# Squared-ReLU attention feeding a gated convolution layer: z's tiles moved by 64 bytes, first pair handled tile by tile, and a tail order written out

## The chip, the cores and the metric

The kernel runs on one NeuronCore of a Trainium2 chip. The metric is the time of one execution on the device, in microseconds, as the median over several executions. A core has TensorE (matmuls, results in PSUM), VectorE, ScalarE, GpSimd, and SyncE, which here only issues DMAs. Each engine runs its own instructions in order, and they wait for each other by semaphores.

## The reference

Batch 4, sequence 3136, model width 256, 64 columns of z, hidden width 1024, all float32:

```python
scores = (1.0 / S) * np.matmul(z, z.transpose(0, 2, 1))
attn = np.maximum(scores, 0.0) ** 2
x = u * np.matmul(attn, v)
h = np.maximum(x @ w_in, 0.0)
conv_out[s] = sum(conv_w[k] * h[s + k - 1] for k in range(3))   # zero at both ends of a sequence
out = (h * sigmoid(conv_out)) @ w_out
```

## The kernel before, in words

Every product is made of three matmuls in a rounded float32 format: an operand is split into a high part (ScalarE rounds it) and a low part (VectorE or GpSimd subtracts), and high x high, low x high and high x low are added in PSUM.

The queries are cut into 28 blocks n, seven in each batch: 448 columns in the first three batches and 512, 512, 512, 448, 448, 448, 256 in the last. The keys of a batch are 25 tiles of 128, in 13 pairs p (the last pair, LAST = 12, has one tile). z has 64 rows, so the two tiles of a pair e = 0, 1 use the upper and lower half of TensorE side by side; AV (attend), the up and the down projection are also cut into upper and lower half matmuls that run beside each other. Two matmuls of 64 rows side by side are called a pair of matmuls below.

A step (n, p) is, on TensorE: attend(n, p, False), the first half of attn x v for pair p; middle, a piece of the up or down projection of the block before; the scores of the pair three further on (AHEAD = 3); attend(n, p, True), the second half; end. ScalarE takes the scores out (relu_scores, L602), rounds attn of the pair two further on (round_attn, L611), then what feed lists for the block before (rounding, gate, first tap, relu_h), then rounds pieces of z, v and w (round_piece, L589). VectorE squares (multiply, L751), splits attn (split_attn, L772), makes the other two taps (convolve L797, convolve_last L805), the gated product (apply_gate, L811) and its split (split_gated, L818). What feed does in which step stands in the tables USUAL and NARROW (block 26).

z, v and w come in pieces of 512 columns through a ring of six buffers raw; FIRST_AT gives the order and the step in which each is rounded. In batch 0 GpSimd splits all pieces but the first (split_piece, L926); the counting semaphores piece_rounded and piece_split tell how many are done, and SyncE reloads a buffer by them. The moving operands attn, x and g are made by shifted(), which puts them SHIFT = 16 words, 64 bytes, behind a 256-byte line; z_mv, the moving operand of the scores, is allocated at the line.

PSUM has four pairs of banks: ps_s (scores), ps_av, ps_h (up projection), ps_y (down projection). Scores use ps_s, but for (0,1) in ps_h, (0,2) and (1,3) in ps_y. So scores (n, p) wait until VectorE has squared pair p - 1 of the same bank pair.

At the start TensorE runs seven pairs of blank matmuls (BLANKS, L386), the scores of pairs 0 to 2, three more pairs of blanks, and then AV of (0,0), which waits until both tiles of the pair are rounded (one instruction) and split (one instruction). ScalarE rounds z piece 0 and v piece 0 before it takes out the first scores.

At the end of a block VectorE multiplies AV's two banks with u (gate_by_u, L781; x_ready), ScalarE rounds x (L617), VectorE splits it (L787). AV of the next block waits for both products, the up projection for the split.

In the tail (after block 27's last AV) TensorE runs block 27's up projection, four pairs F of 256-column tiles at full array height (L505), with block 26's down pairs 2 and 3 in between and behind (L521), and then block 27's down pairs 0 to 3. ScalarE and VectorE run a loop over steps t: feed for block 26 and the entries of ALONE for block 27. Down of a pair waits for gated_split and for the end of the pair before it (down_done). Results go to y_sb, which waits for the store of block 26 (y_stored), and out in two stores.

## Time and profile before

| | us |
|---|---|
| median of 3 runs | 1603.0 |
| lowest and highest | 1602.76, 1604.79 |
| profiled execution, its time | 1603.29 |
| profiled execution, span from first to last instruction | 1601.5 |
| TensorE matmuls busy | 1591.9 |
| VectorE busy | 1389.5 |
| ScalarE busy | 1168.8 |
| GpSimd busy | 36.9 |

The span is counted from the first instruction of the program to the last; the time has some 1.8 us around it. Busy times come from one profiled execution. An instruction's duration includes its start and drain, and the next one of the same engine can begin up to 0.1 us before the end of the one before. Idle time before an instruction is put down to whoever released it. PE is TensorE, PEld its weight load, DVE VectorE, ACT ScalarE, POOL GpSimd, SPq the issuing queue of SyncE.

### The profile page before, as it was taken

The page shows a single profiled execution, that of the slowest core. Times are in us where ns is not written, and L with a number is a line of the kernel's source. Part 1 is how long each engine was busy: PE and PEld are TensorE (multiplying, and loading weights), DVE is VectorE, ACT ScalarE, POOL GpSimd, SP SyncE. Part 2 cuts the span into 40 slices and gives each one's busy share as a digit, 9 for nine tenths or more (in the row PEclk, how much of TensorE's full clock was granted, in tenths as well). Part 3 has the DMA queues.
Part 4 walks back from the last instruction along what each step waited for, and adds up shares of the span by engine and source line. Part 5 has one row for each costly group of instructions (what it writes and reads, how often), then busy time and mean ns, then how long its engine had stood idle before and what let it go on. Part 6 is the DMA issues. An engine that isn't in the chain of part 4 may idle for free.

```text
span 1601.5 us, 37743 instructions
## 1 busy us (share of the span) xinstructions
PE 1591.9 (99%) x15608; PEld 1575.2 (98%) x15608; DVE 1389.5 (87%) x1935; ACT 1168.8 (73%) x2014; POOL 36.9 (2%) x28
## 2 busy tenths in 40 slices
PE   9999999999999999999999999999999999999998
PEld 8999999999999999999999999999999999999997
DVE  7898888899988888889998888888999888888887
ACT  8777677777777767778777677777877676677776
POOL 6200000000000000000000000000000000000000
PEclk9999999999999999999999999999999999999999
DMA  5100000111000000011200000002110000000000
GB/s 159 40 19 19 24 19 30 53 45 59 22 30 19 31 13 19 30 52 45 68 30 13 19 30 13 19 30 70 50 48 33 13 20 14 19 32 15 28 8 31
DMA packets 29770, 53.16 MB, mean 33 GB/s; under 512 B 2720, under 2 KB 19744, under 8 KB 29600
## 3 DMA queue, kind: packets, MB, share of 16 engines
q1 hardware_dynamic: 29600, 50.76, 9.9%
q8 instruction: 124, 2.03, 0.5%
q14 instruction: 46, 0.38, 0.1%
HBM read 37.89 MB, written 12.85 MB: 32 GB/s over the span
## 4 chain that ended last, share of the span: by engine, by line
PE 98%; ACT 1%; DVE 1%; issue 0%; DMA 0%; POOL 0%; SPq 0%; ACTq 0%
PE ps_av L439 51%; PE ps_h L461 16%; PE ps_y L485 16%; PE ps_s L378 13%; PE ps_y L521 0%; ACT attn_hi L611 0%; DMA raw<-v_all 0%; ACT attn L602 0%; PE ps_s L521 0%; PE ps_s L410 0%; PE ps_s L418 0%; PE ps_s L415 0%; POOL v_lo L926 0%; DVE v_lo L818 0%; ACT v_hi L589 0%
## 5 line engine op out<-in xcount | busy, mean ns | idle before, releaser
L602 ACT ACTIVATE attn<-ps_s 128x448 f32<-128x448 f32 (+2 forms) x666 | 326.2, 543 | 388.3 <-PE ps_s L378 388.2
L751 DVE SCALAR_TENSOR_TENSOR attn<-ps_s,attn 128x448 f32<-128x448 f32 (+2 forms) x666 | 383.8, 617 | 135.0 <-ACT attn L602 133.7
L439 PE MATMUL ps_av<-attn_hi,v_hi 64*128 64x448 f32 (+2 forms) x2744 | 468.4, 361 | 1.9 <-DVE x_sb L781 0.9
L439 PE MATMUL ps_av<-attn_lo,v_hi 64*128 64x448 f32 (+2 forms) x2744 | 466.5, 359 | 0.0
L439 PE MATMUL ps_av<-attn_hi,v_lo 64*128 64x448 f32 (+2 forms) x2744 | 465.6, 359 | 0.2
L772 DVE TENSOR_TENSOR attn_lo<-attn,attn_hi 128x896 fp32r<-128x896 f32 (+3 forms) x364 | 385.6, 1059 | 56.4 <-ACT attn_hi L611 30.9
L439 PEld LDWEIGHTS ps_av<-attn_hi,v_hi 64*128 64x128 f32 x2744 | 337.7, 184 | 5.6 <-issue 3.6
L439 PEld LDWEIGHTS ps_av<-attn_hi,v_lo 64*128 64x128 f32 x2744 | 338.3, 184 | 2.7 <-POOL v_lo L926 1.3
L439 PEld LDWEIGHTS ps_av<-attn_lo,v_hi 64*128 64x128 f32 x2744 | 337.1, 184 | 1.7 <-DVE attn_lo L772 0.3
L611 ACT ACTIVATE attn_hi<-attn 128x896 fp32r<-128x896 f32 (+3 forms) x364 | 336.8, 925 | 0.0
L378 PE MATMUL ps_s<-z_mv,z_hi 64*128 64x448 f32 (+2 forms) x1328 | 290.8, 363 | 0.5 <-DVE attn L751 0.5
L461 PE MATMUL ps_h<-x_lo,w_hi 64*128 64x448 f32 (+1 forms) x864 | 207.1, 363 | 0.0
L461 PE MATMUL ps_h<-x_hi,w_lo 64*128 64x448 f32 (+1 forms) x864 | 207.0, 362 | 0.0
L461 PE MATMUL ps_h<-x_hi,w_hi 64*128 64x448 f32 (+1 forms) x864 | 206.7, 362 | 0.2 <-issue 0.2
L485 PE MATMUL ps_y<-g_lo,w_hi 64*128 64x448 f32 (+2 forms) x832 | 200.7, 363 | 0.0
L485 PE MATMUL ps_y<-g_hi,w_lo 64*128 64x448 f32 (+2 forms) x832 | 200.5, 363 | 0.0
L485 PE MATMUL ps_y<-g_hi,w_hi 64*128 64x448 f32 (+2 forms) x832 | 200.1, 362 | 0.0
L378 PEld LDWEIGHTS ps_s<-z_mv,z_hi 64*128 64x128 f32 x1328 | 185.6, 184 | 3.1 <-DVE attn L751 1.6
L378 PE MATMUL ps_s<-z_mv,z_lo 64*128 64x448 f32 (+2 forms) x664 | 157.7, 363 | 0.0
L797 DVE SCALAR_TENSOR_TENSOR g_sb<-h_sb,taps,g_sb 128x448 f32<-128x448 f32 (+3 forms) x218 | 141.2, 689 | 0.0
L805 DVE SCALAR_TENSOR_TENSOR g_sb<-h_sb,taps,g_sb 128x448 f32<-128x448 f32 (+3 forms) x218 | 140.1, 683 | 0.0
L652 ACT ACTIVATE g_sb<-h_sb,taps 128x448 f32<-128x448 f32 (+3 forms) x218 | 134.3, 669 | 0.0
(117 smaller groups left out, 1894.4 us busy)
## 6 DMA issues: line engine op xcount, KB each, us to landing
raw<-v_all SPq DMA_DIRECT2D x48, 256.0 KB, 2.7
u_sb<-u_win SPq DMA_DIRECT2D x24, 448.0 KB, 3.7
out<-y_sb SPq DMA_DIRECT2D x21, 448.0 KB, 2.9
z_raw<-z_win SPq DMA_DIRECT2D x24, 224.0 KB, 3.7
raw<-z_all SPq DMA_DIRECT2D x12, 256.0 KB, 3.5
raw<-w_all SPq DMA_DIRECT2D x8, 256.0 KB, 2.9
u_sb<-u_win SPq DMA_DIRECT2D x3, 512.0 KB, 3.5
out<-y_sb SPq DMA_DIRECT2D x3, 512.0 KB, 2.6
```

Source lines behind the costliest of these rows:

```text
L378: done = mm(scores_bank(n, p)[:, e, 0:WIDTHS[n]], w[rows, at:at + P], z_mv[rows, n % 2, z, 0:WIDTHS[n]], start=k == 0, stop=k == 2)
L439: done = mm(ps_av[:, c, 0:WIDTHS[n]], v[rows, j * MODEL + c * P:j * MODEL + (c + 1) * P], a[rows, 2 * slot(n, p) + e, 0:WIDTHS[n]], start= ...
L461: done = mm(ps_h[:, e, 0:WIDTHS[m]], w[rows, at:at + P], x[rows, c, 0:WIDTHS[m]], start=k == 0 and not second, stop=k == 3 * CM - 1 and se ...
L485: done = mm(ps_y[:, c, 0:outputs(m)], w[rows, at:at + P], g[rows, e, 0:outputs(m)], start=F == 0 and e == 0 and k == 0 and not second, sto ...
L602: act.activation(attn[:, slot(n, p), e, 0:WIDTHS[n]], scores_bank(n, p)[:, e, 0:WIDTHS[n]], ACT.Relu, scale=1.0 / SEQ / SEQ).then_inc(relu ...
L611: act.activation(attn_hi[:, at:at + k, 0:WIDTHS[n]], attn[:, slot(n, p), 0:k, 0:WIDTHS[n]], ACT.Copy).then_inc(attn_rounded, 1)
L652: act.activation(gated(m, f // 2)[:, f % 2, 0:outputs(m)], h_sb[:, f, 0:outputs(m)], ACT.Copy, scale=taps[:, 0, f:f + 1]).then_inc(tap0_re ...
L751: dve.scalar_tensor_tensor(a, scores_bank(n, p)[:, e, 0:WIDTHS[n]], 0.0, a, ALU.max, ALU.mult).then_inc(attn_ready, 1)
L772: dve.tensor_tensor(attn_lo[:, at:at + k, cols], attn[:, slot(n, p), 0:k, cols], attn_hi[:, at:at + k, cols].bitcast(F32), ALU.subtract).t ...
L797: dve.scalar_tensor_tensor(g, h_sb[:, f, HALO:HALO + outputs(m)], taps[:, 1, f:f + 1], g, ALU.mult, ALU.add).then_inc(tap1_ready, 1)
L805: dve.scalar_tensor_tensor(g, h_sb[:, f, 2 * HALO:2 * HALO + outputs(m)], taps[:, 2, f:f + 1], g, ALU.mult, ALU.add).then_inc(conv_ready, 1)
```

## The change

It has five parts.

1. z_mv is allocated with SHIFT words in front, so that it starts 64 bytes behind the line, like the other moving operands.
2. The first pair is handled tile by tile. v piece 0 is rounded by VectorE (round_v0), v piece 1 by GpSimd (round_v1), and z piece 1 is loaded ahead of v piece 1 and split by VectorE. ScalarE rounds the two tiles of attn (0,0) in two instructions (round_half), VectorE splits them in two (split_half), and TensorE's attend_first takes all three products of tile 0, then those of tile 1. Semaphores of their own tell of these steps (v0_rounded, v1_rounded, v1_split, half_rounded, half_split), and the helpers rounded and split_done translate a piece's place into the semaphore and the count. One pair of blanks stays after the first scores instead of three.
3. Scores of block 0 go round over ps_s, ps_h and ps_y (p % 3), and those of (1,0) to (1,3) use ps_h, ps_y, ps_s, ps_y. scores_read gives the square that each waits for: pair p - 3 in block 0.
4. At the end of block 0 ScalarE copies AV's second bank to x_sb (copy_av) ahead of its relu, VectorE's second product reads that copy, and AV of block 1 waits for the first product and the copy.
5. The tail's order on ScalarE and VectorE is written out instead of the loop. The gate of (26,3) comes before the taps of (27,1), the rest is interleaved, and the last pair (27,3) is gated, multiplied, rounded and split tile by tile. down loops over the two tiles outside and the two output halves inside. The last outputs are copied to u_sb, so they don't wait for the store of block 26.

The core of the diff:

```diff
-        z_mv = sb("z_mv", [P, 2, 2, PITCH], F32R)
+        z_mv = sb("z_mv", [P, SHIFT + 4 * PITCH], F32R)[:, SHIFT:].rearrange("p (b r k) -> p b r k", b=2, r=2)
...
-BLANKS_AFTER = 3
+BLANKS_AFTER = 1
...
-            if n == 0 and p < AHEAD:
-                return (ps_s, ps_h, ps_y)[p]
-            return ps_y if (n, p) == (1, AHEAD) else ps_s
+            if n == 0:
+                return (ps_s, ps_h, ps_y)[p % 3]
+            return (ps_h, ps_y, ps_s, ps_y)[p] if n == 1 and p <= AHEAD else ps_s
+
+        def scores_read(n, p):
+
+            if n == 0:
+                return 2 * (p - 2)
+            if n == 1:
+                return TILES + 2 * p + {0: -3, 1: -3, 3: -2}.get(p, 0)
+            return n * TILES + 2 * p
...
+            def attend_first():
+
+                cols = slice(0, WIDTHS[0])
+                pe.wait_ge(*rounded(1))
+                for e in range(2):
+                    pe.wait_ge((half_rounded, attn_rounded)[e], 1)
+                    for k, (v, a) in enumerate(((v_hi, attn_hi), (v_lo, attn_hi), (v_hi, attn_lo))):
+                        if e == 0 and k == 1:
+                            pe.wait_ge(*split_done(1))
+                        if k == 2:
+                            pe.wait_ge((half_split, attn_split)[e], 1)
+                        for rows, c in ((UPPER, 0), (LOWER, 1)):
+                            done = mm(ps_av[:, c, cols], v[rows, e * MODEL + c * P:e * MODEL + (c + 1) * P],
+                                      a[rows, e, cols], start=e == 0 and k == 0, stop=False)
...
-                    if p == 0 and n > 0:
+                    if p == 0 and n == 1:
+                        pe.wait_ge(x_ready, 1)
+                        pe.wait_ge(av_copied, 1)
+                    if p == 0 and n > 1:
                         pe.wait_ge(x_ready, n * CM)
...
+            def copy_av():
+
+                act.wait_ge(attn_used, 2 * PAIRS)
+                act.activation(x_sb[:, 1, 0:WIDTHS[0]], ps_av[:, 1, 0:WIDTHS[0]], ACT.Copy).then_inc(av_copied, 1)
...
             round_piece(0, 0)
-            round_piece(0, 1)
             relu_scores(0, 0)
+            round_half(0)
+            round_half(1)
             relu_scores(0, 1)
-            round_attn(0, 0)
             round_piece(0, 2)
             relu_scores(0, 2)
             round_attn(0, 1)
-            round_piece(0, 3)
...
+            relu_and_tap(0)
+            gate(b, 3)
+            relu_and_tap(1)
+            gate(m, 0)
+            round_gated(b, 3)
+            relu_and_tap(2)
+            round_gated(m, 0)
+            gate(m, 1)
+            relu_and_tap(3)
+            round_gated(m, 1)
+            gate(m, 2)
+            copy_y(b)
+            round_gated(m, 2)
+            gate_end(0)
+            gate_end(1)
+            round_end(0)
+            round_end(1)
...
             split_piece(0, 0)
+            round_v0()
             multiply(0, 0)
+            split_half(0)
+            split_half(1)
             multiply(0, 1)
-            split_attn(0, 0)
+            split_piece(0, 2)
             multiply(0, 2)
             split_attn(0, 1)
...
+            convolve_last(b, 3)
+            all_taps(0)
+            apply_gate(b, 3)
+            convolve(m, 1)
+            split_gated(b, 3)
+            convolve_last(m, 1)
+            apply_gate(m, 0)
+            convolve(m, 2)
+            split_gated(m, 0)
+            convolve_last(m, 2)
+            apply_gate(m, 1)
+            convolve(m, 3)
+            split_gated(m, 1)
+            apply_gate(m, 2)
+            convolve_last(m, 3)
+            split_gated(m, 2)
+            apply_end(0)
+            apply_end(1)
+            split_end(0)
+            split_end(1)
...
+            split_piece(1)
+            round_v1()
+            split_piece(3)
+            for g in range(4, NF):
                 split_piece(g)
```

relu_and_tap(F) is relu_h and first_tap of both tiles of pair F; all_taps(F) is convolve and convolve_last; the steps with _end do the work of gate, apply_gate, round_gated and split_gated for one tile of pair 3.

## Rows read from the trace of the kernel before

**Rows 1.** The page, part 1: busy time, share of the span, instructions.

```profile
PE 1591.9 (99%) x15608; PEld 1575.2 (98%) x15608; DVE 1389.5 (87%) x1935; ACT 1168.8 (73%) x2014; POOL 36.9 (2%) x28
```

**Rows 2.** The waits of TensorE: us in total, times, longest us.

```profile
PE ps_y L521 <- DVE v_lo L818: 1.8, 1, 1.8
...
PE ps_av L439 <- DVE x_sb L781: 0.9, 1, 0.9
...
PE ps_s L378 <- DVE attn L751: 0.5, 1, 0.5
```

**Rows 3.** Groups by shape on TensorE: count, busy us, mean ns, idle before.

```profile
L378 PE MATMUL ps_s<-z_mv,z_hi 64*128 64x448 f32 x1136 | 249.2, 363 | 0.5 <-DVE attn L751 0.5
L461 PE MATMUL ps_h<-x_lo,w_hi 64*128 64x448 f32 x768 | 182.6, 359 | 0.0
...
L378 PE MATMUL ps_s<-z_mv,z_lo 64*128 64x448 f32 x568 | 135.7, 363 | 0.0
```

**Rows 4.** Timeline of TensorE, 303 us: start us, us, what.

```profile
303.14 0.36 PE L461 MATMUL ps_h<-x_hi,w_hi 64*128 64x448 f32 x1
...
303.74 0.37 PE L378 MATMUL ps_s<-z_mv,z_hi 64*128 64x448 f32 x1
...
304.36 0.36 PE L439 MATMUL ps_av<-attn_hi,v_hi 64*128 64x448 f32 x1
```

**Rows 5.** Timeline of all engines, 6 to 14 us.

```profile
6.30 0.96 ACT L602 ACTIVATE attn<-ps_s 128x448 f32<-128x448 f32 x2
6.47 1.29 POOL L926 TENSOR_TENSOR v_lo<-raw,v_hi 128x512 fp32r<-128x512 f32 x1 [6.03 <-ACT v_hi L589]
...
6.86 1.16 DVE L751 SCALAR_TENSOR_TENSOR attn<-ps_s,attn 128x448 f32<-128x448 f32 x2 [1.34 <-ACT attn L602]
...
8.04 0.95 ACT L611 ACTIVATE attn_hi<-attn 128x896 fp32r<-128x896 f32 x1
...
9.03 1.09 DVE L772 TENSOR_TENSOR attn_lo<-attn,attn_hi 128x896 fp32r<-128x896 f32 x1
...
13.70 0.37 PE L378 MATMUL ps_s<-z_mv,z_hi 64*128 64x448 f32 x2
```

**Rows 6.** Timeline, the same split of z alone and beside GpSimd.

```profile
4.43 0.62 DVE L836 TENSOR_TENSOR z_mv<-z_raw,z_mv 128x448 fp32r<-128x448 f32 x1
...
26.25 2.15 POOL L926 TENSOR_TENSOR v_lo<-raw,v_hi 128x512 fp32r<-128x512 f32 x1
...
27.16 1.72 DVE L836 TENSOR_TENSOR z_mv<-z_raw,z_mv 128x448 fp32r<-128x448 f32 x1
```

**Rows 7.** Timeline, 49 to 54.6 us, the first block boundary.

```profile
49.10 1.15 DVE L781 TENSOR_TENSOR x_sb<-ps_av,u_sb 128x448 f32<-128x448 f32 x2
...
53.12 1.08 DVE L787 TENSOR_TENSOR x_lo<-x_sb,x_hi 128x896 fp32r<-128x896 f32 x1
...
54.44 0.37 PE L461 MATMUL ps_h<-x_hi,w_hi 64*128 64x448 f32 x2
```

**Rows 8.** Timeline of the tail, engine by engine.

```profile
1577.99 0.21 ACT L628 ACTIVATE h_sb<-h_sb 128x4 f32<-128x4 f32 x1
...
1579.78 0.19 ACT L628 ACTIVATE h_sb<-h_sb 128x4 f32<-128x4 f32 x1
...
1580.38 0.88 DVE L797 SCALAR_TENSOR_TENSOR attn<-h_sb,taps,attn 128x258 f32<-128x258 f32 x2
...
1585.97 1.09 DVE L818 TENSOR_TENSOR v_lo<-g_sb,v_hi 128x896 fp32r<-128x896 f32 x1 [0.26 <-ACT v_hi L666]
...
1589.18 0.69 DVE L818 TENSOR_TENSOR v_lo<-attn,v_hi 128x516 fp32r<-128x516 f32 x1
...
1587.12 0.48 PE L521 MATMUL ps_y<-v_hi,w_hi 128*128 128x448 f32 x1 [1.83 <-DVE v_lo L818]
...
1595.12 0.36 PE L521 MATMUL ps_s<-v_hi,w_hi 128*128 128x258 f32 x1
...
1596.93 0.36 PE L521 MATMUL ps_s<-v_hi,w_hi 128*128 128x258 f32 x1
```

**Rows 9.** Busy time by engine in a stretch, then clock, DMA share, GB/s.

```profile
1587.63:1591.04 3.41, 3.41 (x11) 2.98 (x9) 3.41 (x9) 2.28 (x5) 0.00 (x0) 0.50 0.00 0
```

More of the change, by code:

```diff
@@ L110 @@
     "up": {0: 0, 1: 1, 2: 2, 3: 3},
-    "taps": {0: 0, 1: 1, 2: 2, 3: 3},
-    "gate": {1: 0, 2: 1, 3: 2, 4: 3},
-    "round": {2: 0, 3: 1, 4: 2, 5: 3},
     "down": {4: 0, 5: 1, 6: 2, 7: 3},
@@ L187, in program @@
         x_ready = sem("x_ready")
+        av_copied = sem("av_copied")
         x_rounded = sem("x_rounded")
@@ L206, in program, with rounded, split_done @@
         y_closed = [sem(f"y_closed{c}") for c in range(CM)]
+        def rounded(at):
+            return {1: (v0_rounded, 1), 3: (v1_rounded, 1)}.get(at, (piece_rounded, at + 1 - (at > 1) - (at > 3)))
+        def split_done(at):
+            return (v1_split, 1) if at == 3 else (piece_split, at + 1 - (at > 3))
         def batch_of(n):
@@ L419, in last_scores @@
                    ).then_inc(scores_ready, 1)
+            def attend_first():
[11 more added lines that the diff above has]
+                                      a[rows, e, cols], start=e == 0 and k == 0, stop=False)
+                            if e == 1 and k == 2:
+                                done.then_inc(attn_turned, 1)
             def attend(n, p, second):
+                if n + p == 0 and not second:
+                    attend_first()
+                    return
                 if second:
@@ L425, in attend @@
                 else:
-                    pe.wait_ge(piece_rounded, place(batch_of(n), "v", p) + 1)
+                    pe.wait_ge(*rounded(place(batch_of(n), "v", p)))
                     pe.wait_ge(attn_rounded, n * PAIRS + p + 1)
-                    if p == 0 and n > 0:
+                    if p == 0 and n == 1:
+                        pe.wait_ge(x_ready, 1)
+                        pe.wait_ge(av_copied, 1)
+                    if p == 0 and n > 1:
                         pe.wait_ge(x_ready, n * CM)
@@ L510, in down @@
             def down(m, F):
-                pe.wait_ge(gated_split, m * FP + F + 1)
+                parts = m == BLOCKS - 1 and F == FP - 1
+                if not parts:
+                    pe.wait_ge(gated_split, m * FP + F + 1)
                 pe.wait_ge(down_done, 2 * (m * FP + F))
@@ L516, in down @@
                 g_hi, g_lo = gated_parts(m, F)
-                for c in range(CM):
-                    for e in range(2):
+                for e in range(2):
+                    if parts:
+                        pe.wait_ge(end_gated_split, e + 1)
+                    for c in range(CM):
                         at = CM * FF + (2 * F + e) * MODEL + c * P
@@ L695, in step @@
             def step(n, p):
+                if n == 0 and p == LAST:
+                    copy_av()
                 if ahead_of(n, p, AHEAD):
@@ L780, in gate_by_u @@
                 for c in range(CM):
-                    dve.tensor_tensor(x_sb[:, c, cols], ps_av[:, c, cols], u_sb[:, c, cols], ALU.mult
+                    source = ps_av
+                    if m == 0 and c == 1:
+                        dve.wait_ge(av_copied, 1)
+                        source = x_sb
+                    dve.tensor_tensor(x_sb[:, c, cols], source[:, c, cols], u_sb[:, c, cols], ALU.mult
                                       ).then_inc(x_ready, 1)
```

123 lines of the change are left out of this document (79 added, 44 removed).

## The prediction

> **What bounds the kernel now.** I read the page's engine table first: TensorE is busy for 1591.9 us of a span of 1601.5 us [rows 1]. Little is left to win by removing waits, and any change in the pace of a matmul counts thousands of times. So I read three things in this order. The waits of TensorE [rows 2] name the few stalls that the profile sees: 1.8 us before the tail's down projection, 0.9 us at the first block boundary, 0.5 us before one scores step. The groups by shape [rows 3] and a stretch of the timeline in the steady part [rows 4] give the pace. The timelines of the head [rows 5], of the shared work of VectorE and GpSimd [rows 6], of the first block boundary [rows 7] and of the tail [rows 8, 9] give the chains around the stalls. What the reader is to see: the middle 1500 us are bound by TensorE's own stream, the ends by chains through ScalarE and VectorE.
>
> **Part 1: z's moving tile 64 bytes later.** All other moving operands already start 64 bytes into a 256-byte line; z_mv alone starts on the line. In rows 3 the 448-wide scores matmuls last 363 ns, the up projection's of the same size 359 ns. In rows 4 a stream does three x matmuls between 303.14 and 303.74, 0.60 us, and then the three z matmuls between 303.74 and 304.36, 0.62 us: 7 ns more for each. Elsewhere the surplus is smaller, and the mean of 4 ns from rows 3 is the one I use. Two half-array matmuls run side by side, so the cost on the path is 4 ns for every two. 1136 + 568 matmuls are 852 pairs, 3.4 us; the 448-wide last scores, the 512-wide and the 256-wide ones are some 130 pairs more, which I take at half that surplus, 0.3 us. The sum is 3.7 us if z reaches the pace of x exactly. No row shows a z tile off the line. The bounds: no gain, since the surplus may come from something else that z alone has (its weights, its PSUM bank); above, 4.6 us, if the AV matmuls that overlap a slow z stream gain too, about 1 ns on some 850 of them. A loss is not excluded either; it is a rival below. I take 3.2 us, because the operand's place is the only address difference that I can find between the slow group and the others.
>
> **Part 2: the head.** Before, the first scores are read at 6.30 (until then ScalarE rounds v piece 0, which GpSimd splits from 6.47 for 1.29 us), squared at 6.86, rounded as a pair at 8.04 and split as a pair at 9.03 for 1.09 us; AV starts after the rounding, and the step ends where scores start again at 13.70 [rows 5]. After: ScalarE no longer rounds v0, so relu starts when the scores are there, about 5.9. VectorE rounds v0 meanwhile and squares tile 0 from 6.5 to 7.1. ScalarE rounds it by 7.7, tile 1 by 8.2 (a 448 piece at half of the 0.95 us row plus its fixed part: 0.55 us). The splits end at 8.3 and 8.9. TensorE comes off its blanks (one instead of three) at 7.9 and runs both tiles almost without a stop, to 9.15. Before, the last operand came at 9.03 + 1.09 = 10.12 and TensorE was done half a microsecond later: 1.5 us are won there. This is not kept. Pair (0,1) is now behind: its square starts only after the second half's split, 8.8 to 9.9, its rounding ends at 11.3. TensorE has done the scores and the second half (0.6 + 1.2 us) by 11.0 and waits 0.3 us. Then the split of (0,1) stands behind three things on VectorE: the square of (0,1), the new split of z piece 1 (0.6 us), the square of (0,2) (1.07 us). It ends at 12.6, TensorE has used up its other operands at 12.15, and the step ends at 13.1: a gain of 0.6 us against 13.70.
> The other end is worse. GpSimd now rounds v1 and splits it in the same time. Where both engines read two SBUF tensors they exclude each other: VectorE's z split at 27.16 took 1.72 us, where the same operation at 4.43 took 0.62, while GpSimd's v split ran from 26.25 to 28.40 [rows 6]. If the z piece 1 split and one half split meet GpSimd so, the chain is 0.5 to 1.0 us longer and the step ends at 13.6 to 14.1, 0.4 us late at worst. The rounding on GpSimd has no row; between nothing and the 2.15 us of its slowest split I take the 1.3 us of a free one, which ends in time for TensorE. I take +0.2 us for the head, ends -0.4 and +0.8.
> The Trainium skill (SBUF — State Buffer, "SBUF: two separate sides") says that the pair of SBUF ports shared by VectorE and GpSimd is an exclusive lock, held for a whole instruction. By that rule, the trace agrees (1.72 us against 0.62), and the head would give -0.4 us rather than +0.6.
>
> **Part 3: three bank pairs for block 0's scores.** Scores (0,p+3) waited for the square of pair p+2 in the one pair ps_s; now for that of pair p. One wait shows in rows 2, 0.5 us, plus about 0.1 us with which a stopped pair of streams restarts: at 30.0 VectorE was late because of the locked z split of rows 6. With the older square that wait is gone, and what is late next (rounding of that pair) has over 1 us of room. Gain 0.6 us, and 0.1 us for a second, smaller stop at 48.0: 0.7 us.
>
> **Part 4: copy of AV to x_sb at the end of block 0.** It takes the second product off the AV banks, so that TensorE waits for one product and the copy: VectorE's first product starts at 49.10 and ends at 49.7 instead of 50.25. Of the 0.9 us wait [rows 2] 0.6 us go. They come back: the up projection needs x_lo, made from 53.12 for 1.08 us, so ready at 54.2, and it began at 54.44 [rows 7]. TensorE can be at most 0.2 us earlier there. New: ScalarE's copy stands ahead of the scores' relu of (1,2); it waits for AV, which is done 0.6 us before those scores. Gain 0.2 us, ends 0 and 0.2.
> The reordered loads, the GpSimd order and the semaphores of the pieces I cost at nothing: GpSimd's later stalls of TensorE hang on ScalarE's rounding, which hangs on TensorE's own step, and move with it. If that cover is gone the price is one GpSimd split, 1.3 us.
>
> **Part 5: the tail.** Before, TensorE waits until 1587.12 for the split of block 26's last pair, done by 1585.97 + 1.09 = 1587.06 [rows 8]. That wait of 1.8 us is followed by 3.41 us at a granted clock of 0.50, 1.2 GHz, in which TensorE is busy throughout [rows 9]; half of it, 1.7 us, is lost. From then on TensorE is the bound, a pair every 1.81 us (1595.12, 1596.93).
> After: ScalarE's carry, relu and taps of a pair take 1.8 us (from 1577.99 to 1579.78). Block 26's taps are done when VectorE begins those of block 27 at 1580.38, so gate (26,3) starts at 1580.5, ahead of pair 1's taps and not behind them, and takes 0.84 us (the 0.95 us of an 896-wide ScalarE step [rows 5] less its overlap with the next); pair 1's taps to 1583.1; gate (27,0), 0.52 us; rounding (26,3) starts at 1583.6 and is done at 1584.5. VectorE does all taps of pair 0 (two times 0.8 us), the 896-wide product and the first taps of pair 1, and is free then. Split done at 1585.6, down from 1585.65: 1.5 us earlier. TensorE idles 0.4 us, not 1.8, so I take the clock as kept; the projection then needs 2.4 us.
> Now VectorE is the bound: until the split of (27,2) it has 5 half-convolutions of 0.8 us (0.88 us less the overlap) and 6 products or splits of 0.6 us (0.69 us less the overlap) = 7.6 us from 1585.5, so 1593.1, with ScalarE just keeping up (about 2.8 us for a pair, like VectorE). Down (27,2) starts at 1593.3, and 1.8 us later, 1595.1, (27,3), whose single tiles (four VectorE pieces of 0.33 us and two hops) are ready by 1594.8. Against 1596.93 this is 1.8 us; the last copies, now from the third quarter on, and stores cost the same. I take 1.8 us. Below: one more ScalarE hop late on each of three pairs, 0.3 us each, 0.9 us. Above: 2.2 us.
>
> **Sum.** 3.2 + 0.2 + 0.7 + 0.2 + 1.8 = 6.1 us off the profiled execution, whose span is 1601.5 us and time 1603.29 us, so 1597.2 us; the median of the runs is 0.3 us lower, 1603.0, which gives 1596.9 us.
>
> **Rivals.**
> (a) z's place has no effect. For: in rows 3 the whole surplus is 1%, and z differs from x in other ways too. Against: rows 4. The ends alone then give 2.9 us, 1600.1 us.
> (b) The clock falls in the tail all the same. The three idle stretches that stay (0.3, 1.3 and 0.5 us, before pairs 0, 1 and 2) replace one of 1.8 us that had that effect [rows 9]. If it falls where VectorE is the bound it costs nothing; if it falls from pair 2 on, 1.7 us: 1598.6 us.
> (c) Slower: a shifted z may slow the matmuls that run beside it, as the unshifted one is slow itself. There are 7804 pairs of matmuls (15608 instructions, rows 1), so 1 ns of mean pace is 7.8 us. It decides from where it eats the 2.9 us of the ends and 3.2 us more, 0.8 ns. If the 7 ns of rows 4 came to one pair in six, it is 1.2 ns, 9.1 us, and the time 1603.0 - 2.9 + 9.1 = 1609.2 us. Against: beside a slow z the other groups keep their 359 ns today.
> (d) The head turns out late, -0.4 us, and rival (a) holds: 1600.7 us.
>
> **Chances.** Forecast 0.52; (a) 0.22; (b) 0.13; (c) 0.06; (d) 0.07. A difference under about 0.2%, 3.2 us, can't be told from none here. Faster than 1599.8 us: the forecast, (b), and a third of (a): 0.72. Same: two thirds of (a), (d): 0.21. Slower: (c) and a remainder, 0.07. The range: the low end takes part 1 at 4.6, the tail at 2.2, the head at 0.8: 8.5 us, 1594.5, and I give 1594.0; the high end is (d) at 1600.7, and I give 1600.8.
>
> **What would show it.** Part 1: the 448-wide scores group at 359 ns, and every block about 0.13 us shorter, 28 times. Part 2: AV's first matmul near 7.9, more than 1 us sooner, a short wait near 11.3, scores (0,4) near 13.5. Part 3: no wait of the scores group for VectorE's square in block 0. Part 4: AV of block 1 0.6 us sooner after block 0, the up projection not. Part 5: down (26,3) near 1.5 us sooner after the ups, no clock of 0.5 before the last pair, VectorE without idle time until the end. The prediction is wrong if the scores group stays at 363 ns, if another group's mean moves by 1 ns, or if a clock of 0.5 appears in the last 8 us.

## The result and the profile after

| | us |
|---|---|
| median after | 1595.14 (1594.91 to 1596.46) |
| median before, measured alongside | 1603.07 (1602.76 to 1604.79) |
| ratio after to before | 0.9953, 95% interval 0.9940 to 0.9966 |
| profiled execution after: its time, its span | 1595.02, 1593.2 |

The kernel became 7.9 us faster; the forecast was 6.1 us and its range, 1594.0 to 1600.8, holds the time. The page's engine table and the waits of TensorE (total us, times, longest) of the changed kernel:

```profile
PE 1584.1 (99%) x15604; PEld 1560.5 (98%) x15604; DVE 1390.5 (87%) x1940; ACT 1169.3 (73%) x2016; POOL 35.8 (2%) x28
...
PE ps_s L567 <- DVE v_lo L916: 1.4, 2, 1.1
...
PE ps_av L481 <- DVE x_sb L879: 0.8, 1, 0.8
PE ps_av L481 <- DVE attn_lo L855: 0.5, 1, 0.5
PE ps_y L567 <- DVE v_lo L916: 0.4, 1, 0.4
```

TensorE is busy 7.8 us less than in [rows 1] (1591.9), with four instructions fewer, and the span is 8.3 us shorter. So nearly all of the gain is TensorE's own stream getting shorter, and little is the removal of waits: 1.8 us before the down projection [rows 2] has become 0.4, 1.1 and 0.3 us. (The busy time before also holds the 3.41 us at half clock of [rows 9], which no longer occur.) The groups by shape that answer to [rows 3]:

```profile
L397 PE MATMUL ps_s<-z_mv,z_hi 64*128 64x448 f32 x1104 | 235.0, 359 | 0.0
...
L397 PE MATMUL ps_s<-z_mv,z_lo 64*128 64x448 f32 x552 | 125.8, 358 | 0.0
```

The scores' mean fell from 363 to 359 and 358 ns, as forecast. To see where in the span the time went I cut it at the product of AV and u, once in each block. The view of that one line gives count, shortest, mean and longest ns, and the start of its first and of its last instruction; first the kernel before, then the one after (in which one product reads a copy and is not in the group):

```profile
L781 DVE TENSOR_TENSOR x_sb<-ps_av,u_sb x56: 413/616/685, 49.1 to 1575.0; 128x448 f32<-128x448 f32 x48, 128x512 f32<-128x512 f32 x6, 128x256 f32<-128x256 f32 x2
```

```profile
L879 DVE TENSOR_TENSOR x_sb<-ps_av,u_sb x55: 416/616/684, 48.5 to 1568.5; 128x448 f32<-128x448 f32 x47, 128x512 f32<-128x512 f32 x6, 128x256 f32<-128x256 f32 x2
```

| stretch | before | after | difference |
|---|---|---|---|
| head: start to the first product of block 0 | 49.1 | 48.5 | -0.6 |
| body: from there to the last product of block 27 | 1525.9 | 1520.0 | -5.9 |
| tail: from there to the end of the span | 26.5 | 24.7 | -1.8 |

The forecast had 0.9 for the head (parts 2 and 3), 3.2 (and 0.2 of the boundary) for the body, 1.8 for the tail. The body is off most. "Body" means this stretch from here on; it is the best yardstick for z's place, since head and tail are cut away. The four kernels below and above that have z on the line and the rest at 64 bytes (before, pad_only, tail_only, head_only) have bodies of 1525.4 to 1525.9 us, so differences of half a microsecond are scatter.

### The profile page after: what moved, and what is told of

The parts are those of the page before. It is cut to its first block, busy times and chain, and to the rows that moved or that the text cites. A ratio compares the mean times of both kernels' runs of the same rounds, so it can differ in the third digit from the quotient of the medians.

```text
span 1593.2 us, 37744 instructions
## 1 busy us (share of the span) xinstructions
PE 1584.1 (99%) x15604; PEld 1560.5 (98%) x15604; DVE 1390.5 (87%) x1940; ACT 1169.3 (73%) x2016; POOL 35.8 (2%) x28
## 4 chain that ended last, share of the span: by engine, by line
PE 95%; DVE 2%; ACT 1%; issue 1%; POOL 0%; DMA 0%; SPq 0%; ACTq 0%
PE ps_av L481 50%; PE ps_h L503 16%; PE ps_y L527 16%; PE ps_s L397 12%; ACT attn_hi L658 0%; POOL v_lo L1061 0%; DVE v_lo L916 0%; DVE attn_lo L855 0%; DMA raw<-v_all 0%; PE ps_s L567 0%; ACT attn L649 0%; DVE g_sb L903 0%; DVE g_sb L895 0%; PE ps_s L429 0%; DVE attn L834 0%
## 5 line engine op out<-in xcount | busy, mean ns | idle before, releaser
L649 ACT ACTIVATE attn<-ps_s 128x448 f32<-128x448 f32 (+2 forms) x650 | 318.4, 542 | 377.5 <-PE ps_s L397 375.9
L834 DVE SCALAR_TENSOR_TENSOR attn<-ps_s,attn 128x448 f32<-128x448 f32 (+2 forms) x650 | 374.9, 618 | 124.2 <-ACT attn L649 122.4
L481 PE MATMUL ps_av<-attn_hi,v_hi 64*128 64x448 f32 (+2 forms) x2740 | 453.9, 359 | 1.1 <-DVE x_sb L879 0.8
L481 PE MATMUL ps_av<-attn_hi,v_lo 64*128 64x448 f32 (+2 forms) x2740 | 454.0, 359 | 0.3 <-POOL v_lo L1061 0.2
L481 PE MATMUL ps_av<-attn_lo,v_hi 64*128 64x448 f32 (+2 forms) x2740 | 453.3, 359 | 0.5 <-DVE attn_lo L855 0.5
L481 PEld LDWEIGHTS ps_av<-attn_hi,v_hi 64*128 64x128 f32 x2740 | 326.2, 184 | 5.5 <-issue 2.7
L481 PEld LDWEIGHTS ps_av<-attn_hi,v_lo 64*128 64x128 f32 x2740 | 326.2, 184 | 4.0 <-POOL v_lo L1061 1.6
L481 PEld LDWEIGHTS ps_av<-attn_lo,v_hi 64*128 64x128 f32 x2740 | 326.6, 184 | 3.4 <-DVE attn_lo L855 0.9
L397 PE MATMUL ps_s<-z_mv,z_hi 64*128 64x448 f32 (+2 forms) x1296 | 276.1, 360 | 0.0
L397 PE MATMUL ps_s<-z_mv,z_lo 64*128 64x448 f32 (+2 forms) x648 | 148.3, 359 | 0.0
```

The costliest lines, as they stand in the source:

```text
L397: done = mm(scores_bank(n, p)[:, e, 0:WIDTHS[n]], w[rows, at:at + P], z_mv[rows, n % 2, z, 0:WIDTHS[n]], start=k == 0, stop=k == 2)
L481: done = mm(ps_av[:, c, 0:WIDTHS[n]], v[rows, j * MODEL + c * P:j * MODEL + (c + 1) * P], a[rows, 2 * slot(n, p) + e, 0:WIDTHS[n]], start= ...
L649: act.activation(attn[:, slot(n, p), e, 0:WIDTHS[n]], scores_bank(n, p)[:, e, 0:WIDTHS[n]], ACT.Relu, scale=1.0 / SEQ / SEQ).then_inc(relu ...
L834: dve.scalar_tensor_tensor(a, scores_bank(n, p)[:, e, 0:WIDTHS[n]], 0.0, a, ALU.max, ALU.mult).then_inc(attn_ready, 1)
```

## The experiments

Intervals are of the ratio to the kernel before, measured alongside.

### z's place alone, and the memory alone

z_only is the kernel before with part 1 alone; pad_only allocates the same 64 bytes, but behind the tile, so z stays on the line and whatever is allocated later stands where z_only has it.

```diff
-        z_mv = sb("z_mv", [P, 2, 2, PITCH], F32R)
+        z_mv = sb("z_mv", [P, SHIFT + 4 * PITCH], F32R)[:, SHIFT:]...          # z_only
+        z_mv = sb("z_mv", [P, SHIFT + 4 * PITCH], F32R)[:, :4 * PITCH]...      # pad_only
```

> The kernel before with z_mv 64 bytes behind the line and nothing else; as in the changed kernel, all tensors allocated behind it move by 256 bytes. Theory A (z's own place): the 448-wide scores group falls from 363 to 359 ns, from first product of block 0 to that of block 27 the trace takes some 5.9 us less (1525.6 before, 1519.7 in the changed kernel), time 1597.2 us. Theory B (the places of the tensors behind z_mv): the same here, and all of it in pad_only too. Rival C (the shorter body came from the new head's order of the two streams): no gain here, 1603.1 us.

> z_mv stays on the line, but 64 bytes are allocated behind it, so that the tensors behind it move by 256 bytes as in the changed kernel. Theory A: scores at 363 ns, body 1525.6 us, time 1603.1 us. Theory B: the whole gain of the body, 1597.2 us, with scores still at 363 ns or not. Between them: the AV matmuls' part of the gain, about 2 us (mean pace of AV in the 448, 512 and 256-wide blocks down 0.3, 1.5 and 3.7 ns), belongs to the places of the tensors behind and the scores' 4 us to z's own: 1601.1 us.

z_only: 1597.72 us, ratio 0.9967 (0.9955 to 0.9979). pad_only: 1603.18 us, ratio 1.0001 (0.9992 to 1.0010). The product's line and the scores group of z_only:

```profile
L781 DVE TENSOR_TENSOR x_sb<-ps_av,u_sb x56: 416/618/683, 50.0 to 1570.4; 128x448 f32<-128x448 f32 x48, 128x512 f32<-128x512 f32 x6, 128x256 f32<-128x256 f32 x2
...
L378 PE MATMUL ps_s<-z_mv,z_hi 64*128 64x448 f32 x1136 | 242.4, 360 | 0.5 <-DVE attn L751 0.5
```

and the same two of pad_only:

```profile
L781 DVE TENSOR_TENSOR x_sb<-ps_av,u_sb x56: 416/618/686, 49.3 to 1574.9; 128x448 f32<-128x448 f32 x48, 128x512 f32<-128x512 f32 x6, 128x256 f32<-128x256 f32 x2
...
L378 PE MATMUL ps_s<-z_mv,z_hi 64*128 64x448 f32 x1136 | 244.9, 362 | 0.5 <-DVE attn L751 0.5
```

z_only's body is 1520.4 us, 5.5 shorter than before and 5.2 shorter than pad_only's 1525.6. One line of code gives nearly the whole gain of the body, and it is the place of z, not of its followers in memory. Rival (a) is refuted. (Its head came 0.9 us later than before's with the same code, AV waiting 2.1 us and not 0.7 for the first rounding; in pad_only and tail_only, also with the old head, it came 0.2 and 0.1 us later. Heads of equal code differ so much from run to run, so the head's own gain can't be read off a median.)

### The ends alone

tail_only is the kernel before with part 5 alone. The core of its edit on ScalarE:

```diff
+            relu_and_tap(0)
+            gate(b, 3)
+            relu_and_tap(1)
...
+            round_end(1)
```

head_only is the changed kernel with parts 1 and 5 undone, so the loop over steps t and its table are back:

```diff
-        z_mv = sb("z_mv", [P, SHIFT + 4 * PITCH], F32R)[:, SHIFT:]...
+        z_mv = sb("z_mv", [P, 2, 2, PITCH], F32R)
...
+    "taps": {0: 0, 1: 1, 2: 2, 3: 3},
+    "gate": {1: 0, 2: 1, 3: 2, 4: 3},
+    "round": {2: 0, 3: 1, 4: 2, 5: 3},
```

> The kernel before with the tail of the changed kernel (order written out, last pair tile by tile, last outputs in u_sb). Theory: the tail is worth what the two traces show from the last block's product to the end, 26.8 us before and 25.0 us in the changed kernel, 1.8 us: 1601.3 us, with down (26,3) 1.3 us sooner behind the up projection and a full clock until after the last matmul. Rival: the clock falls in the idle time before down (27,1), which costs up to 1.7 us and leaves no gain, 1603 us.

> The kernel before with the new start of block 0 (tiles one by one, z piece 1 and v roundings moved, one pair of blanks), the three bank pairs and the copy of AV, but z_mv on the line and the old tail. Theory: the first product of block 0 starts 0.6 us sooner (48.5 against 49.1) and the up projection 0.7 us sooner, 1602.4 us; scores (0,4) start at 13.7 as before, since the half splits wait for GpSimd's rounding of v1. Rival: the head is worth the 2 us that are missing in the sum of the other parts, 1601 us.

tail_only: 1601.57 us, ratio 0.9992 (0.9983 to 1.0000), span 1599.3. head_only: 1602.62 us, ratio 0.9998 (0.9989 to 1.0007), span 1600.3. The three parts measured apart give 5.3 + 1.4 + 0.4 = 7.1 us of the 7.9: they add up within what medians show. The interval of head_only holds 1 and that of tail_only reaches it, so neither end is by itself a change clear of noise; for the tail there is more than that, as all 11 times of tail_only (1600.98 to 1602.09) lie under the lowest of the 28 taken of the kernel before beside it (1602.32).

head_only has the old tail, with the same wait of TensorE as in [rows 8], and yet another clock. TensorE's timeline, and the busy time in two stretches with the granted clock as the third number from the end:

```profile
1586.38 0.47 PE L566 MATMUL ps_y<-v_hi,w_hi 128*128 128x448 f32 x1 [1.83 <-DVE v_lo L890]
...
1591.99 0.39 PE L566 MATMUL ps_s<-v_hi,w_hi 128*128 128x258 f32 x1 [1.10 <-DVE v_lo L890]
```

```profile
1580.00:1590.00 10.00, 8.05 (x51) 7.24 (x50) 9.37 (x20) 9.60 (x23) 0.00 (x0) 1.00 0.01 2
1590.00:1599.00 9.00, 5.94 (x44) 5.18 (x42) 4.27 (x8) 2.28 (x5) 0.00 (x0) 1.00 0.21 77
```

The clock stays at 1.00 (2.4 GHz) after a wait of 1.83 us, where before, z_only and pad_only show 3.41 us at 0.50 (1.2 GHz) after the same wait. The tail of head_only (from its last product at 1574.3) is 26.0 us against 26.5 before and 26.4 in z_only and pad_only. So the slow stretch of [rows 9] cost about 0.5 us on the path and not the 1.7 us that I gave it: in head_only TensorE is earlier by then, and waits 1.10 us for VectorE's split of (27,1). The bound behind the slow clock was VectorE.

### What is special about the place

Three kernels change the place of z, or of x, in the changed kernel, by slicing the allocation elsewhere. z_128 and z_32 put z 128 and 32 bytes behind the line; x_line puts x_hi and x_lo on the line and leaves z at 64.

```diff
-        z_mv = sb("z_mv", [P, SHIFT + 4 * PITCH], F32R)[:, SHIFT:]...
+        z_mv = sb("z_mv", [P, 2 * SHIFT + 4 * PITCH], F32R)[:, 2 * SHIFT:]...  # z_128
+        z_mv = sb("z_mv", [P, SHIFT // 2 + 4 * PITCH], F32R)[:, SHIFT // 2:]...  # z_32
...
-        x_hi = shifted("x_hi", CM, PITCH)
+        x_hi = sb("x_hi", [P, SHIFT + CM * PITCH], F32R)[:, :CM * PITCH]...    # x_line; x_lo too
```

> The changed kernel with z_mv 128 bytes behind the line instead of 64. Theory 1 (a moving operand is slow only where it starts on the line): scores pace 200.1 ns as in the changed kernel, body 1519.7 us, time 1595.1 us. Theory 2 (64 bytes alone is right, because the other moving operands stand there too): scores back at 203 to 204 ns, body some 1525 us, time 1600.7 us.

> The changed kernel with z_mv 32 bytes behind the line. Theory 1 (only the line's start is slow): 1595.1 us, scores pace 200.1 ns. Theory 2 (64 bytes alone): 1600.7 us. Theory 3 (the slowness falls with the distance from the line): pace between, about 202 ns, and 1597 to 1598 us.

> The changed kernel with x_hi and x_lo, the moving operands of the up projection, on the line; z_mv stays 64 bytes behind it, and all other tensors stay where they are. Theory (the place in the line is what costs, for every moving operand, and a slow group slows the AV pairs that follow as well): the up projection's pace rises from 200.0 to about 203 to 204 ns, 1344 pairs, 4.7 us, and AV's from 200.0 by up to 0.6 ns, 2 us more: 1600 to 1602 us. Rival (something that z alone has, such as its bank pair or its weights, made it slow together with the place): up stays at 200.0 ns and the time at 1595.1 us.

z_128: 1601.60 us, ratio 0.9991 (0.9982 to 1.0000). z_32: 1601.12 us, 0.9987 (0.9978 to 0.9996). x_line: 1601.49 us, 0.9989 (0.9980 to 0.9998). The product's line of z_128, of z_32, and of x_line with two of its groups:

```profile
L879 DVE TENSOR_TENSOR x_sb<-ps_av,u_sb x55: 414/616/683, 48.5 to 1574.8; 128x448 f32<-128x448 f32 x47, 128x512 f32<-128x512 f32 x6, 128x256 f32<-128x256 f32 x2
```

```profile
L879 DVE TENSOR_TENSOR x_sb<-ps_av,u_sb x55: 415/616/684, 50.2 to 1575.7; 128x448 f32<-128x448 f32 x47, 128x512 f32<-128x512 f32 x6, 128x256 f32<-128x256 f32 x2
```

```profile
L879 DVE TENSOR_TENSOR x_sb<-ps_av,u_sb x55: 415/615/684, 48.3 to 1574.5; 128x448 f32<-128x448 f32 x47, 128x512 f32<-128x512 f32 x6, 128x256 f32<-128x256 f32 x2
...
L503 PE MATMUL ps_h<-x_hi,w_hi 64*128 64x448 f32 x768 | 183.4, 365 | 0.4 <-issue 0.2 <-DVE x_lo L885 0.2
...
L397 PE MATMUL ps_s<-z_mv,z_hi 64*128 64x448 f32 x1104 | 241.4, 360 | 0.0
```

The bodies are 1526.3, 1525.5 and 1526.2 us against 1520.0: each loses the whole gain of part 1. So 64 bytes is not "anything but the line", and z is nothing special: put on the line, x is as slow as z was (365 ns where [rows 3] has 359). What was left is that the odd one out among the operands pays, whichever it is. all_line puts all of them (attn, x, g, z) on the line, all_128 puts all at 128 bytes; in all_line the g of the last two blocks keeps its place.

```diff
-            return sb(name, [P, SHIFT + rows * columns], F32R)[:, SHIFT:]...
+            return sb(name, [P, SHIFT + rows * columns], F32R)[:, :rows * columns]...          # all_line
+            return sb(name, [P, 2 * SHIFT + rows * columns], F32R)[:, 2 * SHIFT:]...           # all_128
...
-        z_mv = sb("z_mv", [P, SHIFT + 4 * PITCH], F32R)[:, SHIFT:]...           # and z_mv likewise
```

> The changed kernel with every moving operand of the blocks (z_mv, attn, x, g) on the line; only g of blocks 26 and 27 stays 64 bytes behind. Every allocation stays where it was. Theory 1 (the moving operands must stand at the same place of a line, whichever it is): as fast as the changed kernel, 1595.1 us, body 1519.7 us. Theory 2 (64 bytes behind is a fast place, the line is not): all groups at 203 to 204 ns, 7804 pairs by 3 to 4 ns, 1619 to 1626 us. Theory 3 (it doesn't matter much as long as two places are mixed or not, but the line has its own small price): 1597 to 1603 us.

> The changed kernel with every moving operand of the blocks 128 bytes behind a line; only g of blocks 26 and 27 stays at 64. Theory 1 (the same place for all): 1595.1 us, all groups at 200.0 ns for 448 columns. Theory 2 (64 alone is fast): z was at 201.9 ns and AV at 201.1 when z alone stood at 128; with all there, some 2 to 6 ns on each of 7804 pairs, 1611 us or more.

all_line: 1632.02 us, ratio 1.0179 (1.0165 to 1.0193). all_128: 1623.87 us, 1.0128 (1.0115 to 1.0142). The product's line and two groups of all_line, then the product's line of all_128:

```profile
L879 DVE TENSOR_TENSOR x_sb<-ps_av,u_sb x55: 415/618/685, 48.6 to 1606.0; 128x448 f32<-128x448 f32 x47, 128x512 f32<-128x512 f32 x6, 128x256 f32<-128x256 f32 x2
...
L397 PE MATMUL ps_s<-z_mv,z_hi 64*128 64x448 f32 x1104 | 315.0, 364 | 0.0
...
L481 PE MATMUL ps_av<-attn_hi,v_hi 64*128 64x512 f32 x294 | 53.1, 388 | 0.0
```

```profile
L879 DVE TENSOR_TENSOR x_sb<-ps_av,u_sb x55: 415/618/685, 48.9 to 1600.7; 128x448 f32<-128x448 f32 x47, 128x512 f32<-128x512 f32 x6, 128x256 f32<-128x256 f32 x2
```

"The same place for all" is refuted: the bodies are 1557.4 and 1551.8 us, 37.4 and 31.8 longer. (The traced execution of all_128 was the slowest of its four, 1627.25 us; the medians are 36.9 and 28.7 us above the changed kernel's. Inside that trace the pace changed too, with equal code: the blocks 2 to 6 took 58.0 us on average, the later ones like them 57.2.)

In the body, z away from 64 bytes costs 5.5 to 6.3 us and x 6.2 us. The cost of one pair of matmuls is best read from plain 448-wide blocks, those without a change of batch beside them. They take 56.12 us in z_only and in the changed kernel. z on the line (pad_only) makes them 0.19 us longer, 5.2 ns for each of 36 pairs; x on the line 0.26 us, 5.4 ns for each of 48; all operands together 1.82 us, 6.5 ns for each of 282. So at this width each operand pays about the same by itself, and the costs roughly add. attn and g were never moved alone, so their shares are not measured. The mean time from one pair's start to the next in the same group agrees: 200.0 ns in all 448-wide groups of the changed kernel, some 205.5 ns in all of them in all_line, 204.4 in all_128.

At 512 columns the costs do not add. Blocks 22 and 23 take 63.3 and 63.8 us with all operands at 64 bytes (z_only), 63.8 and 64.4 with z alone on the line (pad_only), 63.4 and 64.0 with x alone there, but 62.9 and 63.2 with all of them there. Here a mixture is what costs most.

The 512-wide group of all_line is not slower but a little faster than in the changed kernel (388 ns against 390 below). by_width makes use of that: in the blocks of 512 columns every moving operand starts on the line, elsewhere at 64 bytes.

```diff
+        def placed(tiles, n):
+            return tiles[WIDTHS[n] == 512]      # shifted() and z_mv now return both views, at SHIFT and at 0
...
-                for k, (v, a) in enumerate(((v_hi, attn_hi), (v_lo, attn_hi), (v_hi, attn_lo))):
+                for k, (v, a) in enumerate(((v_hi, placed(attn_hi, n)), (v_lo, placed(attn_hi, n)), (v_hi, placed(attn_lo, n)))):
```

> The changed kernel, but in the three blocks of 512 columns every moving operand starts on the line; the blocks of 448, 450 and 256 columns keep 64 bytes. Theory (the good place depends on the width; with all operands on the line the two 512-wide blocks without a change of batch took 62.9 and 63.2 us, at 64 bytes 63.3 and 63.8): the stretch from block 21 to 24 gets 1.0 us shorter, the other blocks stay, 1594.1 us. Rival (the first and last of these blocks still overlap work of a 448-wide neighbour at another place, and the mixture costs what it gives): 0.5 us or nothing, 1594.6 to 1595.1 us.

by_width: 1594.55 us (1594.31 to 1595.99), ratio 0.9948 (0.9935 to 0.9962). One 512-wide group, first of the changed kernel, then of by_width with its product's line:

```profile
L481 PE MATMUL ps_av<-attn_hi,v_hi 64*128 64x512 f32 x294 | 55.7, 390 | 0.1
```

```profile
L486 PE MATMUL ps_av<-attn_hi,v_hi 64*128 64x512 f32 x294 | 53.4, 388 | 0.1
...
L884 DVE TENSOR_TENSOR x_sb<-ps_av,u_sb x55: 416/618/685, 48.7 to 1568.0; 128x448 f32<-128x448 f32 x47, 128x512 f32<-128x512 f32 x6, 128x256 f32<-128x256 f32 x2
```

The body is 1519.3 us, 0.7 shorter than the changed kernel's, and the three 512-wide blocks take 61.3, 62.9 and 63.2 us instead of 61.4, 63.3 and 63.8: the 1.1 us are where the edit is. The time is the lowest seen here, but 0.6 us under the changed kernel's, not measured beside it and with overlapping times, so "not slower, probably 0.6 us faster" is all that is shown.

### The collision of VectorE and GpSimd in the head

hold_v1 lets GpSimd round v piece 1 only after the splits of pair (0,0). v1_act takes that rounding from GpSimd and puts it on ScalarE, behind the relu of (0,2).

```diff
+                pool.wait_ge(attn_split, 1)                       # hold_v1, ahead of round_v1's own wait
...
             relu_scores(0, 2)                                     # v1_act
+            act.wait_ge(piece_loaded[3], 16)
+            act.activation(v_hi[:, RAW:2 * RAW], raw[:, 3, :], ACT.Copy).then_inc(v1_rounded, 1)
...
-            round_v1()
```

> The changed kernel, but GpSimd starts rounding v piece 1 only when the second tile's split of pair (0,0) is done, so that the two half splits run alone. Theory (the head's gain is lost where VectorE and GpSimd exclude each other): the two half splits take 1.2 us instead of 1.57, the second ends near 8.9 instead of 9.4, and scores (0,4) start at about 13.3 instead of 13.7 if the split of z piece 1 doesn't meet GpSimd's next one: 1594.8 us. Rival (the meeting only moves: v piece 1's split then holds up the split of z piece 1 or of pair (0,1)): scores (0,4) at 13.7 or later, 1595.1 us or more.

> The changed kernel, but ScalarE rounds v piece 1, behind the relu of (0,2), so that GpSimd is idle while VectorE makes the half splits and the split of z piece 1. Theory: half splits 1.2 us instead of 1.57, split of z piece 1 0.7 us, GpSimd's split of v piece 1 from about 10.5 to 11.8; the low part of (0,1) at 12.8 instead of 13.1 and scores (0,4) at 13.4 instead of 13.72, time 1594.8 us, 0.3 us less. Rival (the meeting moves on to the split of (0,1), or the later rounding of (0,1) on ScalarE takes it back): scores (0,4) at 13.7 or later and 1595.1 us.

hold_v1: 1595.66 us, ratio 0.9952 (0.9939 to 0.9966). v1_act: 1596.15 us, 0.9953 (0.9939 to 0.9967). Neither differs from the changed kernel beyond its spread. The timeline of hold_v1, then of v1_act:

```profile
7.64 1.17 DVE L865 TENSOR_TENSOR attn_lo<-attn,attn_hi 128x448 fp32r<-128x448 f32 x2
...
8.87 0.61 POOL L1069 CAST v_hi<-raw 128x512 fp32r<-128x512 f32 x1 [1.08 <-DVE attn_lo L865]
...
9.56 1.30 POOL L1061 TENSOR_TENSOR v_lo<-raw,v_hi 128x512 fp32r<-128x512 f32 x1
...
9.79 1.62 DVE L949 TENSOR_TENSOR z_lo<-raw,z_hi 128x512 fp32r<-128x512 f32 x1
...
14.04 0.36 PE L397 MATMUL ps_h<-z_mv,z_hi 64*128 64x448 f32 x2
```

```profile
11.17 1.28 POOL L1063 TENSOR_TENSOR v_lo<-raw,v_hi 128x512 fp32r<-128x512 f32 x1 [3.53 <-ACT v_hi L783]
...
11.97 1.43 DVE L857 TENSOR_TENSOR attn_lo<-attn,attn_hi 128x896 fp32r<-128x896 f32 x1 [0.26 <-ACT attn_hi L658]
12.08 0.68 PE L481 MATMUL ps_av<-attn_hi,v_hi 64*128 64x448 f32 x4 [0.69 <-ACT attn_hi L658]
...
13.97 0.36 PE L397 MATMUL ps_h<-z_mv,z_hi 64*128 64x448 f32 x2
```

The half splits are quick in both, 1.17 and 1.16 us for the two against 1.57 in the changed kernel (next section). But the work then meets GpSimd one step on: z's split takes 1.62 us in hold_v1, and the split of (0,1) 1.43 us in v1_act, where TensorE also waits 0.69 us for ScalarE. The scores (0,4) start at 14.04 and 13.97, later than the 13.72 of the changed kernel. The collision moves and does not go away.

## Why the prediction came out as it did

**Part 1, right in its mechanism, and its term too small.** 3.2 us were forecast, with 4.6 as the upper end; z_only measures 5.3 in the median and 5.5 in the body, outside the bounds of this term. The step that failed is the counting of 4 ns on some 980 pairs of scores alone. The scores did what was forecast: worked out as the mean time from the start of one 448-wide pair to that of the next in the same group, they went from 204.2 to 200.1 ns. But AV became quicker too. The first of its three groups, before and after:

```profile
L439 PE MATMUL ps_av<-attn_hi,v_hi 64*128 64x448 f32 x2352 | 402.8, 361 | 1.8 <-DVE x_sb L781 0.9 <-ACT attn_hi L611 0.7
```

```profile
L481 PE MATMUL ps_av<-attn_hi,v_hi 64*128 64x448 f32 x2348 | 387.4, 359 | 1.0 <-DVE x_sb L879 0.8
```

By the prediction's own sign ("if another group's mean moves by 1 ns") this was not allowed to happen. AV's pace went from 200.6 to 200.0 ns; with 2352 matmuls in each of three groups, 3528 pairs, 0.6 ns would be 2.1 us. It is z's place that does it: AV is at 200.6 ns in pad_only and 200.1 in z_only. 512-wide, the scores went from 233.2 to 230.2 and AV from 230.6 to 229.2 ns. Such means leave out the steps from one group to the next, and added up over all groups they give some 7 us, more than the body gained; they show that the gain reaches the neighbours, and not how much lies where. Whole blocks give the size: a plain 448-wide block takes 56.31 us in pad_only and 56.12 in z_only, 0.19 shorter where 0.13 was forecast, and the three 512-wide blocks together are 1.2 us shorter, for which the forecast had no more than a part of 0.3 us. I had the neighbours as a bound ("about 1 ns on some 850 of them") and then took less than the z term itself. How z's place reaches AV's records is not shown, nor is it always AV: in x_line AV kept 200.1 ns, and the scores, with z still at 64 bytes, rose to some 203. An operand's place must be costed by the length of a block, not by the mean of its group.

**Rival (c)** is refuted: the body is 5.9 us shorter. Of the groups beside the scores only two of the 450-wide down projection, 96 matmuls each, rose by as much as 1 ns (364 to 365).

**Part 2, the head: 0 instead of +0.2, inside its bounds.** The timeline of the changed kernel:

```profile
7.80 1.57 DVE L865 TENSOR_TENSOR attn_lo<-attn,attn_hi 128x448 fp32r<-128x448 f32 x2
7.88 1.02 POOL L1068 CAST v_hi<-raw 128x512 fp32r<-128x512 f32 x1
7.91 0.47 PE L452 MATMUL ps_av<-attn_hi,v_hi 64*128 64x448 f32 x2
...
10.37 0.72 DVE L949 TENSOR_TENSOR z_lo<-raw,z_hi 128x512 fp32r<-128x512 f32 x1
...
11.58 0.68 PE L481 MATMUL ps_av<-attn_hi,v_hi 64*128 64x448 f32 x4
...
12.08 1.07 DVE L855 TENSOR_TENSOR attn_lo<-attn,attn_hi 128x896 fp32r<-128x896 f32 x1
...
13.20 0.67 PE L481 MATMUL ps_av<-attn_lo,v_hi 64*128 64x448 f32 x4 [0.54 <-DVE attn_lo L855]
13.72 0.37 PE L397 MATMUL ps_h<-z_mv,z_hi 64*128 64x448 f32 x2
```

AV starts at 7.91, forecast 7.9. The half splits meet GpSimd's rounding (a CAST, 1.02 us beside them, 0.61 alone in hold_v1) and take 1.57 us; z's split, at 0.72, does not collide. TensorE waits 0.54 us for the split of (0,1), and scores (0,4) start at 13.72: the same as the 13.70 of [rows 5], where I had 13.5 as likeliest and 13.1 to 14.1 as ends. The same start stands at 13.81 and 13.92 in tail_only and pad_only, which have the old head, so less than some 0.2 us can't be told from none in one trace. The middle was chosen for fear of a collision, and a collision was there, though with the half splits and not with z's split. It is not shown that it cost the gain: hold_v1 and v1_act take it away, and (0,4) starts no sooner. The Trainium skill (SBUF — State Buffer, "SBUF: two separate sides") says of the pair of ports that VectorE and GpSimd share that a VectorE instruction with two SBUF inputs contends for it with a GpSimd instruction that reads SBUF. The trace agrees, also for GpSimd's one-input CAST beside VectorE's two-input half splits: 1.57 us for the two splits against 1.17 without it, and 1.02 us for the CAST against 0.61.

**Part 3 and the claim that GpSimd's stalls move along: 0.7 us forecast, some 0.6 came, with a stall in it that was costed at nothing.** From the start of scores (0,4) to the first product of block 0 the trace before takes 35.40 us, head_only 34.83 and the changed kernel 34.77. So 0.57 us of the new head are left when z stays on the line, and all of the head's gain comes from here. No wait for VectorE's square is left in block 0, neither at 30.0 nor at 48.0 us; by the starts of the matmuls around them the two had cost some 0.7 and 0.3 us, a little more than the 0.6 and 0.1 forecast. Against that, GpSimd holds TensorE up a little longer than before; the timeline between 16 and 20 us:

```profile
16.96 2.24 POOL L1061 TENSOR_TENSOR v_lo<-raw,v_hi 128x512 fp32r<-128x512 f32 x1 [1.93 <-ACT v_hi L636]
...
19.26 0.67 PE L481 MATMUL ps_av<-attn_hi,v_lo 64*128 64x448 f32 x4 [0.17 <-POOL v_lo L1061]
```

Two more such starts stand at 28.60 and 34.99, each behind a GpSimd split of 1.9 to 2.1 us. The three steps in which they stand, from one start of scores to the next, take 3.46, 3.33 and 3.38 us, where undisturbed ones take 3.00, so some 1.2 us are lost. Before, three such stops (at 25.09, 28.45 and 41.46) had cost about 1.0 us together. I had taken the stalls to move along unchanged, because they hang on ScalarE; but a split beside VectorE takes 2.24 us and not 1.30, and its end decides. Counted on TensorE, the scores that waited at 48.02 now start at 47.19, 0.85 us sooner after (0,4), but the product follows them by 1.29 us and not by 1.08. That part 3 comes out at nearly 0.7 is in part luck: the squares' waits gave more than their terms, and GpSimd and the later product took the rest back. Head and part 3 together gave 0.6 us in this trace and 0.4 us in head_only, forecast 0.9.

**Part 4: right, most of it comes back.** At the first block boundary of the changed kernel:

```profile
49.36 0.68 PE L481 MATMUL ps_av<-attn_hi,v_hi 64*128 64x448 f32 x4 [0.80 <-DVE x_sb L879]
...
53.73 0.47 PE L503 MATMUL ps_h<-x_hi,w_hi 64*128 64x448 f32 x2 [0.16 <-DVE x_lo L885]
```

AV of block 1 starts at 49.36, and at 50.39 in the trace of before: 1.03 us, of which 0.6 come from the head. The up projection starts 0.71 us earlier than in [rows 7]: the 0.6 of the head and 0.1 of its own, where 0.2 were forecast, as it now waits 0.16 us for x_lo. TensorE's wait itself hardly fell, 0.8 from 0.9 us; the product that is saved shows in the start, not in the wait.

**Part 5: right in size, wrong in one of its reasons.** The tail after, TensorE and VectorE:

```profile
1568.18 0.75 DVE L879 TENSOR_TENSOR x_sb<-ps_av,u_sb 128x256 f32<-128x256 f32 x2
...
1578.01 1.09 DVE L916 TENSOR_TENSOR v_lo<-g_sb,v_hi 128x896 fp32r<-128x896 f32 x1 [0.67 <-ACT v_hi L724]
...
1579.16 0.47 PE L567 MATMUL ps_y<-v_hi,w_hi 128*128 128x448 f32 x1 [0.45 <-DVE v_lo L916]
...
1584.77 0.39 PE L567 MATMUL ps_s<-v_hi,w_hi 128*128 128x258 f32 x1 [1.09 <-DVE v_lo L916]
...
1586.78 0.39 PE L567 MATMUL ps_s<-v_hi,w_hi 128*128 128x258 f32 x1 [0.31 <-DVE v_lo L916]
...
1588.55 0.39 PE L567 MATMUL ps_s<-v_hi,w_hi 128*128 128x258 f32 x1
...
1579.10:1592.00 12.90, 9.53 (x60) 8.20 (x60) 9.49 (x22) 7.69 (x19) 0.00 (x0) 1.00 0.14 53
```

Counted from block 27's product at 1568.18 (1574.70 before), down (26,3) starts after 10.98 us and started after 12.42 [rows 8]: 1.4 us sooner, forecast 1.5. Down (27,3) starts after 20.37 us, 22.23 before: 1.9 us, forecast 1.8. The waits in between, 1.09 and 0.31 us, are for VectorE's splits, so VectorE is the bound as forecast, and the clock is at 1.00 throughout (last line): rival (b) did not come. That is not shown to be due to the shorter wait: the clock held in all ten traces with the new tail, but also in head_only, behind the old wait of 1.83 us. What was wrong is the account of the tail before: I held half of the 3.41 us at 1.2 GHz to be lost, 1.7 us, and head_only shows that only some 0.5 us of it lay on the path. The sum was right because it did not use that number: it compared the ready times of the new schedule with the old starts.

**The median.** Head and body are thus 0.6 + 5.9, tail 1.8, 8.3 us in the traces and 7.9 in the medians. The forecast's 6.1 is short by 2.3 us in part 1 and long by 0.3 us in the head and 0.1 us in part 4.

**What stays open.** Why 64 bytes behind a 256-byte line is the quick place for a 448-wide moving operand, when 0, 32 and 128 bytes are slow, and why it is the other way round, though weakly, at 512 columns. Other distances were not tried, nor attn or g alone, nor other widths on their own. Nor do these runs say why the clock fell after the 1.83 us wait in three traces and not in head_only.

## What to carry to other kernels

Where TensorE is busy for 99% of the span, try the place of each moving operand first: one line of code was worth 5.3 of 7.9 us, more than all the reordering at both ends, and all operands together 37 us. Measure the place at the width that is used: at 512 columns the better place was another one. Read the cost of such a place from the length of a whole block, since part of the gain stood in AV's groups, which were not touched. A stretch at the lower clock costs only what the chain behind it does not hide: look at who is late next before taking half of it as lost.
